# Two attention steps as a pair, with the activation tables in opposite order: one fused attention and mixture-of-experts kernel

**Trace summary.** The page is one execution under the profiler, slowest core; times in us unless marked ns, Lnnn a source line. Parts: engine busy times, 40 slices in busy tenths (PEclk is TensorE's granted clock), DMA queues, the critical chain, the costliest instruction groups (busy, mean ns, idle before and its releaser), DMA issues. The chain is left out here.

```text
span 1244.6 us, 26148 instructions
## 1 busy us (share of the span) xinstructions
PE 1082.9 (87%) x10480; PEld 930.1 (75%) x10481; DVE 594.3 (48%) x965; ACT 564.1 (45%) x883; POOL 176.1 (14%) x145
## 2 busy tenths in 40 slices
PE   5767777677777868879899999999989999999997
PEld 3545555556556656657699999999988888888887
DVE  6566455555654654724555556565564121222220
ACT  6666566566466466441144455544453222222211
POOL 2210110101011010110230000000001222222222
PEclk9777767767767666865899999999999999999999
DMA  7421331332223322110643321321100000000000
GB/s 153 96 58 34 76 68 39 66 63 52 59 57 66 60 46 51 22 37 15 240 180 122 121 97 42 121 101 47 56 1 1 26 1 26 19 7 26 7 20 26
DMA packets 172043, 74.80 MB, mean 60 GB/s; under 512 B 152864, under 2 KB 165280, under 8 KB 171936
## 3 DMA queue, kind: packets, MB, share of 16 engines
q1 hardware_dynamic: 168864, 63.87, 20.2%
q0 software_dynamic: 3072, 9.44, 2.3%
HBM read 63.86 MB, written 9.44 MB: 59 GB/s over the span
## 5 line engine op out<-in xcount | busy, mean ns | idle before, releaser
L1104 PE MATMUL B<-xT,W 128*128 x1488 | 173.0, 277 | 2.5 <-issue 2.4
L1104 PEld LDWEIGHTS B<-xT,W 128*128 128x128 f32 x1488 | 170.7, 193 | 2.9 <-issue 2.9
L1026 DVE TENSOR_TENSOR W2l<-W,W2h 128x768 fp32r<-128x768 f32 x124 | 113.2, 955 | 37.4 <-ACT W2h L926 37.0
L1294 PE MATMUL L<-zT,high 128*128 128x512 f32 x324 | 126.8, 391 | 2.6 <-DVE low L1250 2.6
L1294 PE MATMUL L<-zT,low 128*128 128x512 f32 x324 | 126.7, 391 | 0.0
L1294 PE MATMUL L<-zT_low,high 128*128 128x512 f32 x324 | 126.6, 391 | 0.0
L926 ACT ACTIVATE W2h<-W 128x768 fp32r x124 | 104.6, 847 | 34.2 <-PE B L1122 31.8
L724 PEld LDWEIGHTS KV<-vblk,k3n 64*96 64x96 f32 x768 | 86.4, 196 | 37.5 <-issue 37.5
L724 PE MATMUL KV<-vblk,k3n 64*96 64x96 f32 x768 | 95.2, 286 | 1.2 <-DVE M L589 1.1
L750 PE MATMUL PH<-mats,ysb 128*128 128x128 f32 x72 | 21.3, 432 | 81.5 <-ACT ysb L372 81.5
L1202 POOL TENSOR_TENSOR h_low<-h_full,hz 128x512 fp32r<-128x512 f32 x36 | 46.4, 1289 | 314.0 <-ACT hz L1235 314.0
(11 more groups left out here) (182 smaller groups left out, 2124.0 us busy)
## 6 DMA issues: line engine op xcount, KB each, us to landing
W<-in_moe_w SPq DMA_DIRECT2D x16, 1536.0 KB
are<-in_a_re SPq DMA_DIRECT2D x12, 384.0 KB, 4.6
aim<-in_a_im SPq DMA_DIRECT2D x12, 384.0 KB, 5.2
qin<-in_q SPq DMA_DIRECT2D x24, 192.0 KB, 3.2
kin<-in_k SPq DMA_DIRECT2D x24, 192.0 KB, 3.5
vin<-in_v SPq DMA_DIRECT2D x24, 192.0 KB, 2.8
vblk<-in_v SPq DMA_DIRECT2D x96, 48.0 KB, 2.4
attention_rows<-ysb SPq DMA_DIRECT2D x24, 192.0 KB, 2.0
```

The source lines that it names most:

```text
L1026: nc.vector.tensor_tensor(W2l[:, g], w2raw[:, bass.ds(base + g * GC, GC)], W2h[:, g], ALU.subtract).then_inc(s["w2_low_ok"], 1)
L1104: ins = nc.tensor.matmul(banks[2 * p + half][:, j % 4 * P:(j % 4 + 1) * P], W1[:, w, c * FF + j * P:c * FF + (j + 1) * P], xf[:, bass.ds(x ...
L1294: ins = nc.tensor.matmul(out_, stationary(a_, c), moving(b_, c), start=(c == 0 and k == 0), stop=(c == count - 1 and k == 2))
```

**Old kernel.**

| | us |
|---|---|
| median of 3 runs | 1247.47 (1246.11 to 1250.42) |
| profiled execution: its own time | 1246.37 |
| profiled execution: span of the trace | 1244.6 |
| mean granted clock of TensorE over the span | 0.862 of full |
| busy in the span: PE, PEld, DVE, ACT, POOL | 1082.9, 930.1, 594.3, 564.1, 176.1 |

**Task.**

```
mag = sqrt(a_re^2 + a_im^2);  scale = min(mag, 0.999) / (mag + 1e-6)
for t in range(768):                                   # per batch (4) and head (8), head size 48, complex state
    S  = (a_re + i a_im)[t] * scale[t] * S + k[t] v[t]^T
    y[t] = q[t] . real(S)
x = rows of y (3072 x 384)
x = top-1 mixture of 8 experts (384 -> 1024 -> 384), gated by softmax and sigmoid of two logits
out = max(x w1, x w2, x w3) @ w_out                    # 384 -> 768 -> 384
```

**Patch.** Each engine's `step(n)` is replaced by `even(n)` and `odd(n + 1)`, called in turn. Over a pair, ACT's preloads are Sin, Sqrt, Exp in the even step and Exp, Ln, Sin in the odd one, so that an even step begins with the table that the odd one ended with, and the other way round. The parameter chain of a half is spread over four steps, each with one stage: `root` (squares, magnitude, absolute) in an even step, `logged` (denominator, cap, logs) in the next odd one, `seeded` (seed_turn, flips, log_ratio, log_decay) in the next even one and `angled` (exact_den, exact_rden, tangent, angle, signed) in the odd one after. SP loads half h at the end of the odd step in which half h - 2 is `angled`, and `squares` of it stands in the even step right after.

`onward`, for which the sum at the tail of a chunk is taken, is done one step later, for tile n + 1 in place of n + 2. `factors` of tiles n + 1 and n + 2 are both done in the even step, in bank Y in place of LX, and `steps_out` of both come after both products. `logits` are done for two tiles at once in the odd step, in bank TK in place of PH, and `logits_out` is the last instruction of ACT's odd step; the next `turned` of k waits for it. `x_rows` comes one step later. `rounded` and `cos_sin` stand ahead of the Exp part in the even step and behind it in the odd one. `absolute` and `logs` use tile `seed` in place of `turn`. Ahead of the loop there are four table loads fewer.

The core of the diff (indentation cut; of the new step functions the lines taken out, those of `step`, are left away, as they stand above):

```diff
-    h = late(n)
-    if h is not None and h + 2 < HALVES:
-        sp.wait_ge(s["flip_ok"], h + 1)
-        sp.wait_ge(s["ratio_ok"], h + 1)
-        load_a(sp, h + 2)
+    h = half((n + 3) // 2 + 2)
+    if n % 2 == 1 and h is not None:
+        sp.wait_ge(s["flip_ok"], h - 1)
+        sp.wait_ge(s["ratio_ok"], h - 1)
+        load_a(sp, h)
...
 def absolute(h):
-    wait(act, s["phi_sum"], 2 * h - 2)
-    nc.scalar.activation(part(turn, h), part(are, h), ACT.Abs).then_inc(s["abs_re_ok"], 1)
+    wait(act, s["mag_ok"], h + 1)
+    nc.scalar.activation(part(seed, h), part(are, h), ACT.Abs).then_inc(s["abs_re_ok"], 1)
...
     wait(act, s["den_ok"], h + 1)
-    nc.scalar.activation(part(turn, h), part(ratio, h), ACT.Ln).then_inc(s["den_log"], 1)
+    nc.scalar.activation(part(seed, h), part(ratio, h), ACT.Ln).then_inc(s["den_log"], 1)
     wait(act, s["capped_ok"], h + 1)
     nc.scalar.activation(part(capped, h), part(capped, h), ACT.Ln).then_inc(s["logs_ok"], 1)
     nc.scalar.activation(part(mag, h), part(mag, h), ACT.Ln, bias=soft[:]).then_inc(s["logs_ok"], 1)
...
 def steps_out(n):
-    wait(act, s["f_ok"], n + 1)
+    wait(act, s["f_ok"], min(n + n % 2 + 1, NT))
     wait(act, s["s_ok"], n - 3)
-    nc.scalar.activation(heads(fac, n % B), LX[0:C2, 0:H * FACTORS].rearrange("c (h r) -> c h r", r=FACTORS), ACT.Exp).then_inc(s["fac_ok"], 1)
+    nc.scalar.activation(heads(fac, n % B), Y[0:C2, (n + 1) % 2 * H * FACTORS:((n + 1) % 2 + 1) * H * FACTORS].rearrange("c (h r) -> c h r", r=FACTORS), ACT.Exp).then_inc(s["fac_ok"], 1)
...
+    wait(act, s["lg_ok"], n // 2)
     nc.scalar.activation(xT[:, n % 2], PH[:, 0:DM], ACT.Copy).then_inc(s["xt_out"], 1)
 def logits_out(n):
-    wait(act, s["lg_ok"], n + 1)
-    nc.scalar.activation(lg[:, n, :], PH[:, 0:2 * E], ACT.Copy).then_inc(s["lg_out"], 1)
...
+    wait(act, s["lg_ok"], n // 2 + 1)
+    nc.scalar.activation(lg[:, n:n + 2, :], TK[:, 0:4 * E].rearrange("p (i e) -> p i e", e=2 * E), ACT.Copy).then_inc(s["lg_out"], 1)
+def even(n):
     m = n + 2 if n + 2 < NT else None
+    e = n + 1 if n + 1 < NT else None
+    root, seeded = half(n // 2 + 3), half(n // 2 + 2)
+    if n < NT:
         turned_q(n, 0)
         turned_k(n, 0)
+    if 2 <= n <= NT + 1:
+        x_rows(n - 2)
+    if root is not None:
+        squares(root)
     if m is not None:
+        rounded(m)
+    if n < NT:
         turned_q(n, 1)
         turned_k(n, 1)
     if m is not None:
+        nc.scalar.preload_act_table(ACT.Sin)
+        cos_sin(m)
+    if 1 <= n <= NT:
+        y_rows(n - 1)
+    if n == 0:
+        nc.scalar.preload_act_table(ACT.Sqrt)
+        magnitude(2)
+        absolute(2)
+    if root is not None:
+        nc.scalar.preload_act_table(ACT.Sqrt)
+        magnitude(root)
+    if n == 0:
+        nc.scalar.preload_act_table(ACT.Ln)
+        logs(2)
+    if e is not None:
+        nc.scalar.preload_act_table(ACT.Exp)
+        onward_out(e)
+    if seeded is not None:
+        seed_turn(seeded)
     if m is not None:
+        decays(m)
+    if e is not None:
+        steps_out(e)
     if m is not None:
         steps_out(m)
+    if root is not None:
+        absolute(root)
+def odd(n):
+    m = n + 2 if n + 2 < NT else None
+    e = n + 1 if n + 1 < NT else None
+    logged, angled = half((n + 5) // 2), half((n + 3) // 2)
+    if n < NT:
+        turned_q(n, 0)
+        turned_k(n, 0)
+    if e is not None:
+        nc.scalar.preload_act_table(ACT.Exp)
+        onward_out(e)
+    if 2 <= n <= NT + 1:
+        x_rows(n - 2)
+    if m is not None:
+        decays(m)
+    if n < NT:
+        turned_q(n, 1)
+        turned_k(n, 1)
+    if logged is not None:
+        nc.scalar.preload_act_table(ACT.Ln)
+        logs(logged)
+    if m is not None:
         nc.scalar.preload_act_table(ACT.Sin)
+    if 1 <= n <= NT:
+        y_rows(n - 1)
+    if m is not None:
+        rounded(m)
+    if angled is not None:
+        angle(angled)
+    if m is not None:
         cos_sin(m)
+    if 3 <= n:
+        logits_out(n - 3)
...
 nc.scalar.preload_act_table(ACT.Sqrt)
 act.wait_ge(s["zeroed"], 4)
 squares(0)
+magnitude(0)
 absolute(0)
-magnitude(0)
-act.wait_ge(a_in[1], 32)
+magnitude(1)
 absolute(1)
-magnitude(1)
 nc.scalar.preload_act_table(ACT.Ln)
 logs(0)
 logs(1)
 nc.scalar.preload_act_table(ACT.Exp)
 seed_turn(0)
+decays(0)
 seed_turn(1)
-decays(0)
+onward_out(0)
+steps_out(0)
+decays(1)
 nc.scalar.preload_act_table(ACT.Sin)
 angle(0)
-nc.scalar.preload_act_table(ACT.Exp)
-onward_out(0)
-nc.scalar.preload_act_table(ACT.Sin)
 rounded(0)
+angle(1)
 cos_sin(0)
-angle(1)
-nc.scalar.preload_act_table(ACT.Exp)
-steps_out(0)
-decays(1)
 rounded(1)
-onward_out(1)
-steps_out(1)
-nc.scalar.preload_act_table(ACT.Sin)
 cos_sin(1)
-for n in range(NT + 1):
-    step(n)
-act.wait_ge(s["lg_out"], NT)
+squares(2)
+for n in range(0, NT + 2, 2):
+    even(n)
+    odd(n + 1)
+act.wait_ge(s["lg_out"], NT // 2)
         @block.vector
         def _(dve):
...
     wait(dve, s["angle_ok"], h + 1)
     wait(dve, s["flip_ok"], h + 1)
+    wait(dve, s["phi_sum"], 2 * h - 2)
     nc.vector.scalar_tensor_tensor(out=part(turn, h), in0=part(flip, h).bitcast(F32), scalar=1.0, in1=part(ratio, h),
                                    op0=ALU.add, op1=ALU.mult).then_inc(s["turn_ok"], 1)
...
+def even(n):
     m = n + 2 if n + 2 < NT else None
+    e = n + 1 if n + 1 < NT else None
+    root, seeded = half(n // 2 + 3), half(n // 2 + 2)
     first_state(n)
     kept(n, 0)
+    if e is not None:
+        faded(e)
+    if n == 0:
+        square_sum(2)
     added(n, 0)
     kept(n, 1)
     added(n, 1)
     kept(n, 2)
     if m is not None:
         reduced(m)
+    if root is not None:
+        square_sum(root)
+    if e is not None:
+        rotated(e)
+    across(n)
+    if n == 0:
+        denominator(2)
+        cap(2)
     added(n, 2)
     kept(n, 3)
+    added(n, 3)
+    if seeded is not None:
+        flips(seeded)
     masks(n)
+    if seeded is not None:
+        log_ratio(seeded)
+    if e is not None:
+        carried_keys(e)
+    if seeded is not None:
+        log_decay(seeded)
+def odd(n):
+    m = n + 2 if n + 2 < NT else None
+    e = n + 1 if n + 1 < NT else None
+    logged, angled = half((n + 5) // 2), half((n + 3) // 2)
+    first_state(n)
+    kept(n, 0)
+    if e is not None:
+        faded(e)
+    if logged is not None:
+        denominator(logged)
+        cap(logged)
+    added(n, 0)
+    kept(n, 1)
+    added(n, 1)
+    kept(n, 2)
+    if angled is not None:
+        exact_den(angled)
+    across(n)
+    added(n, 2)
+    kept(n, 3)
     added(n, 3)
+    if angled is not None:
+        exact_rden(angled)
+        tangent(angled)
+    if e is not None:
+        rotated(e)
+    masks(n)
+    if m is not None:
+        reduced(m)
+    if e is not None:
+        carried_keys(e)
+    if angled is not None:
+        signed(angled)
 square_sum(0)
 self_squares(1)
...
+    wait(pe, s["tail_ok"], n)
     nc.tensor.matmul(LX[:, 0:DM], mats[:, C_NEAR, :], heads(lm, n % B)[:, :, 0, :], start=True, stop=True).then_inc(s["near_ok"], 1)
...
 def factors(n):
-    wait(pe, s["tail_ok"], n + 1)
+    wait(pe, s["lm_ok"], n // 2 + 1)
+    wait(pe, s["fac_ok"], n - (n + 1) % 2)
+    wait(pe, s["y_out"], n - 2 + n % 2)
     for j in range(H):
         x = lm[:, n % B * H + j].rearrange("p c d -> p (c d)")
-        ins = nc.tensor.matmul(LX[0:C2, j * FACTORS:(j + 1) * FACTORS], x, cuts, start=True, stop=True)
+        at = ((n + 1) % 2 * H + j) * FACTORS
+        ins = nc.tensor.matmul(Y[0:C2, at:at + FACTORS], x, cuts, start=True, stop=True)
     ins.then_inc(s["f_ok"], 1)
...
+    if what == "k" and x == 0:
+        wait(pe, s["lg_out"], n // 2 - 1)
...
+    wait(pe, s["fac_ok"], min(n + 1 + (n + 1) % 2, NT))
...
 def gate_rows(n):
     wait(pe, s["y_out"], n + 1)
-    wait(pe, s["lg_out"], n)
+    wait(pe, s["xt_out"], n)
     wait(pe, s["phase_ok"], min(n + 4, NT))
...
 def logits(n):
-    wait(pe, s["xt_out"], n + 1)
-    for c in range(KD):
-        ins = nc.tensor.matmul(PH[:, 0:2 * E], xT[:, n % 2, c * P:(c + 1) * P], wg[:, c, :], start=(c == 0), stop=(c == KD - 1))
+    wait(pe, s["xt_out"], n + 2)
+    wait(pe, s["k_ev"], min(2 * n + 8, 2 * NT))
+    for i in range(2):
+        for c in range(KD):
+            ins = nc.tensor.matmul(TK[:, i * 2 * E:(i + 1) * 2 * E], xT[:, (n + i) % 2, c * P:(c + 1) * P], wg[:, c, :],
+                                   start=(c == 0), stop=(c == KD - 1))
     ins.then_inc(s["lg_ok"], 1)
+def even(n):
     m = n + 2 if n + 2 < NT else None
+    e = n + 1 if n + 1 < NT else None
+    if n < NT:
         turned(n, 0, "q")
         turned(n, 0, "k")
+        key_values(n, 0)
+    if m is not None:
+        phases(m)
+    if n < NT:
+        turned(n, 1, "q")
+        turned(n, 1, "k")
+    if 1 <= n <= NT:
+        values(n - 1)
+    if n < NT:
+        key_values(n, 1)
+    if e is not None:
+        onward(e)
+    if n < NT:
+        score(n)
+    if e is not None:
+        factors(e)
```

(107 more changed lines are left out.)

49 lines of the change are left out of this document (4 added, 45 removed).

**Estimate beforehand.** The attention was taken as bound by waits and a clock they lower. Savings of 5 ahead of the loop, 82 in eight pairs, 15 + 11 and 3 at the end make 116 us: 1131 us for the median, range 1070 to 1205.

**After the run.** The edit saved 7.7% of the run time.

The changed kernel takes 1153.1 us (1147.4 to 1158.8, four runs) against 1249.0 of the kernel before on the same chip: a ratio of 0.923, 95% interval 0.918 to 0.929, faster by 95.8 us. The forecast was 1131, range 1070 to 1205.

The account below looks back on a forecast made before the run.

Parts of the forecast that it names:

- The likeliest case: Attention pairs set by a loop from squares to squares, ACT waiting about 6 us for aim: 1131 us; 45% including its variant.
- The pair: 37.5 forecast: Eight pairs, tiles 2 to 17: each falls from 47.7 to 37.5 us, 82 us together.
- the saved loads aren't saved: Preloads naming a loaded table load it again, 16 us and some on the last pairs: 1149; within the forecast's 45%.
- Step (a): Start of a pair: squares, rounded, DVE's work; score starts at 5.1 us, PE idles 3.6 us and the clock falls.
- Ahead of the loop: Before the first step, four table loads go: 4 x 1.28 = 5 us saved.
- The last pairs: Pairs 18 and 20, no load to wait for: save 15 + 11 us; last pair and drain 3.
- a cost of 0.8 a pair: Even step: turned of k waits for logits_out, behind cos_sin; priced between 0 and 1.5 us a pair, 0.8 taken.
- The queue of DVE, taken to be never the last: DVE's queue in the attention never sets the pair, though DVE is busy 69% at 37 us and 88% at 29.
- Number 4: Rival: the two preloads that name a loaded table load it again: 1149; a variant within the forecast's 45%.
- the clock is above 0.70: Judges the rival that the attention's clock stays at 0.70, a pair of 42 to 43 us: 1188; 23%.
- the wait for the load did not hide: Judges the rival that PE stays warm or the load hides, pairs of 33.5 or 29 us: 1090 or 1054; 19%.
- PE is not at 1.2 GHz throughout: Judges the rival of half clock throughout, PE working 48 to 51 us a pair: slower, 1255; 10%.

Follow-up runs that it names:

- run 1: Changed kernel with four slots in place of two for a_re and a_im, each half loaded one pair of steps earlier: 1114 us.
- Run 2: Changed kernel without the two preloads that name the table already loaded (Sin in the even step, Exp in the odd): 1136.8 us, ratio 0.909.
- run 3: Changed kernel with both four slots and the earlier load, and the two preloads of an already loaded table taken out: 1106.6 us, ratio 0.885.
- run 8: Kernel of run 3 with denominator and cap moved behind the second added in DVE's odd step: 1138.3 us, ratio 0.912.

**Why the prediction was right, and where it was not.**

- *The side and the size.* 116 us were forecast, 96 came. That they lie so close is in part luck: the eight pairs brought 25 us less than forecast, the stretch ahead of tile 0 some 6 less, the last pairs 10 more. The likeliest case, a loop from `squares` to `squares` through SP's queue, is the one that the profile shows, and run 1 shows that it bound the pairs. Its wait, forecast at 6 us eight times, is 7.0; from ysb to `squares` 12.3 in the mean for 11.0.
- *The pair: 37.5 forecast, 40.6 measured*, 25 of the 82 us missing. Two terms were short. From ysb to `squares` it is 12.3 us for 11.0, 11 of the 25. From `squares` to ysb it is 28.2 for 26.5, the other 14, and there the variant "the saved loads aren't saved" held: six loads, as before. Run 2, which has the four loads of the main case, has pairs of 37.9 us, 26.2 of them from `squares` to ysb, so the sum was right for the kernel that it assumed. Run 2 prices the two loads at 16 us, what the forecast gave that rival.
- *The clock.* Step (a), PE idle 3.6 us ahead of `score`, came in four of the eight pairs, with 3.2 to 6.1 us. In the other four PE does not stand there: the clock falls at the short stops around `gate_rows` and `turned`, KV runs at 1.2 GHz and PE is busy until then. It falls again at the 2.42 us ahead of `near`, twice in such a pair and not once. Both kinds have nearly the same length, so where the fall lies mattered little to the sum. The clock came to 0.75 over the eight pairs, the lower end of the 0.75 to 0.85 of the forecast.
- *Ahead of the loop:* 5 us forecast, and QT of step 0 does start at 43.72 in place of 48.37 us. But from 31 to 78 us the granted clock is 0.51, before 0.75, and tile 0 is 0.8 us late: the bounds given for the first pair (4 either way) just miss it.
- *The last pairs* gave 39 us for 29 forecast: with no half to load, PE and ACT run at 26 to 30 us a pair, near the 29 worked out for a hidden load.
- *Which part brings the gain* was read wrongly. The sum of the prediction goes by the loop and gives the parts no price of their own, but it says that with the tail sums most of 45.8 us of waits go, and takes the logits part as a cost of 0.8 a pair. The waits did go (45.8 to 0.8). Alone, though, the logits part gives 61 and the tail sums cost 31. In both the length of a wait in the list is not what the part is worth. ACT's wait for `onward` ran beside PE's own work; the stop of PE between `gate_rows` and `logits` has a short row (0.58 us), but the product behind it, which the loop had to pass, has none.
- *The queue of DVE, taken to be never the last*, is nearly so in the changed kernel, where `gate_rows` waits six times for `reduced`, 4.2 us in all (one is the 0.77 us above). With the load hidden it is not: run 3 has 14.1 us of waits of PE for `added`, and the first row shown in run 8 is one of them.
- *The rivals.* Number 4 came as a variant of the forecast, as told. The others did not: the clock is above 0.70, the wait for the load did not hide, and PE is not at 1.2 GHz throughout.

Not settled: why the clock falls behind stops of 0.77 and 0.60 us in every second pair and stays up in the others, where the rows of before show the fall behind idle stretches of 2.6 and 4.2 us; what, beyond the load, the pairs' table order gives by itself, since it was not run without the tail sums; and whether Ln and Exp need a table each, as the kernel takes it, since no run tried them under one.

**What to carry to other kernels.**

Waits in a list do not add, and parts of a change do not either: price a part by what the loop then goes through, and look for the one transfer or instruction that the new order brings from several steps ahead to the step right before. A load that moves behind a queue of other DMAs starts when those are issued: here 5.6 to 7.0 us after the event that released the first of them. After a change that shifts the order on all engines, measure with parts undone as well as alone: one part hid behind another here, and two extra buffers gave the changed kernel more than any further reordering. What the clock is worth depends on what sets the loop: little to be seen while the load did, up to 12 us a pair once it was hidden.

**What the hardware showed beside.**

DVE and POOL hold each other up. In the changed kernel `first_state` on DVE takes 1718 ns in the mean over 16 tiles, in the kernel before 545, for the same shape (the first two fences below, the groups by line of either kernel); in the timeline it starts 0.11 us behind POOL's multiplication and ends 0.4 us behind it:

```profile
L604 DVE TENSOR_TENSOR M<-state,fac 96x384 f32<-96x384 f32 x16 | 27.5, 1718 | 21.3 <-issue 18.7 <-ACT fac L350 2.6
```
```profile
L576 DVE TENSOR_TENSOR M<-state,fac 96x384 f32<-96x384 f32 x16 | 8.7, 545 | 0.0
```
```profile
206.18 1.86 POOL L276 TENSOR_TENSOR qn<-qe,trig 128x768 f32<-128x768 f32 x1 [8.96 <-ACT trig L331]
...
206.29 2.17 DVE L604 TENSOR_TENSOR M<-state,fac 96x384 f32<-96x384 f32 x1
```

The Trainium skill (GPSIMD Engine Reference, Specifications) says that GpSimd shares its SBUF interfaces with VectorE and names instructions with two SBUF inputs; the row agrees and gives the price, 1.2 us a tile in the mean. How long the two overlap decides: it is 2.17 or 2.18 us where POOL's multiplication runs beside it for 1.76 us, 1.25 for 0.84, and 0.55 without. POOL's own row grows little there (1.86 us for 1.81), but its `qe<-qin,grow` takes 1.9 us in place of 1.0 where a DVE instruction on 128x768 starts while it runs, and 4.26 in run 8, where `denominator` and `cap` start beside it too. The new order put the two side by side, and no step of the prediction had it.

The second thing is that a preload of the table already loaded is carried out, for the full 1.28 us (L395, at 217.38 us above).
